# Routing of a mixture of experts moved from a stage of its own into the tiles of the layer before it

## The diff under test

Routing is done tile by tile inside the SoLU slots, and the block `route` is gone.

- PE: `gate` of tile i-1 stands in the middle of `down` of tile i. Two bf16 matmuls of 8 columns, the triangle of ones on the tile's one-hot and ones on the sum of earlier one-hots, give the positions of tile i-2 (`positions`); they stand between the first and second third of the up projection, in columns 8 to 15 of the gate's bank.
- ACT: an exponential of 8 logits after each copy of x2 (`gate_exps`).
- DVE: `pick_expert` (6 operations on 8 columns or one) after `top`; `weight_rows` and `place_rows` (8 operations) between `lnt_lo` and `normalise`, in place of the copy of logits.
- POOL: sends the x2 tile with an indirect DMA straight to its sorted places in `x2_sorted`. Each row carries 512 values, the token's number and its weight (514 columns).
- In attention, POOL makes an empty row and SP fills `x2_sorted` with it, two stores of 128 rows in each of 12 heads, since places without a token must hold a number that is out of bounds.
- In the experts SP loads x and `info` with plain DMAs from `x2_sorted`, between the loads of weights, and POOL only scatters.
- The constants are 104 columns narrower.

```diff
+            if n == 1 and positions is not None:
+                positions(i - 4)
...
+                for i in range(EMPTY * h, min(EMPTY * (h + 1), SLOT_TILES)):
+                    sp.dma_start(x2_dram[P * i:P * (i + 1), :], empty_row[:, :]).then_inc(filled, 16)
+            sp.wait_ge(filled, 16 * SLOT_TILES)
...
-            for i in range(PW - RAW):
-                store(i, i % 2)
-                load(i + RAW)
...
+            def send(i):
+                s = i % 2
+                pool.wait_ge(x2_out, i + 1)
+                pool.wait_ge(weight_step, 2 * (i + 1))
+                pool.wait_ge(place_step, PLACE * (i + 1))
+                Gp.indirect_dma_start(x2_dram, bass.IndirectOffsetOnAxis(ap=place[s][:, 0:1].bitcast(U32), axis=0),
+                                      x2[s][:, :], None, bounds_check=PLACES - 1,
+                                      oob_is_err=False).then_inc(stored[s], 16)
...
+            for i in range(NT):
                 if i >= 3:
                     start.cut_x_low(pool, i, i % 2)
+                if i >= 5:
+                    send(i - 5)
+                if i < PW:
...
+            for i in range(NT - 5, NT):
+                send(i)
...
+            def gate_exps(i):
+                act.wait_ge(neg_done, i + 1)
+                if not below(i, 1):
+                    act.wait_ge(weight_step, 2 * i)
+                nc.scalar.activation(ex[:, :], lg, ACT.Exp, bias=neg_lg[:, 0:1],
+                                     accum_out=total[:, 0:1]).then_inc(ex_done, 1)
...
+            def pick_expert(i):
+                dve.wait_ge(lg_full, i + 1)
+                V.tensor_reduce(top[:, :], lg, AX.X, ALU.max).then_inc(pick, 1)
+                dve.wait_ge(pick, PICK * i + 1)
+                V.scalar_tensor_tensor(ranked[:, :], lg, top[:, 0:1], rank, ALU.is_equal, ALU.mult).then_inc(pick, 1)
...
+            def place_rows(i, s):
+                k = PLACE * i
+                dve.wait_ge(pos_full, i + 1)
+                V.tensor_tensor(mine[:, :], last_pos_ps if below(i, NT) and i == NT - 1 else pos_ps, hot16[:, :], ALU.mult).then_inc(pos_read, 1)
+                V.tensor_tensor(before16[:, :], before16[:, :], hot16[:, :], ALU.add)
...
+            def positions(i):
+                if below(i, 1):
+                    pe.wait_ge(constants, 2)
+                pe.wait_ge(hot_done, i + 1)
+                last = isinstance(i, int) and i == NT - 1
+                if not last:
+                    pe.wait_ge(ex_done, i + 1)
...
+            def load_x(g):
+                b = g % XB
+                if g >= XB:
+                    sp.wait_ge(x_here[b], 16 * (g // XB))
+                    sp.wait_ge(xt_full, g - XB + 1)
+                sp.dma_start(x_in[b][:, :], x2_dram[P * g:P * (g + 1), 0:DM]).then_inc(x_here[b], 16)
```

More of the change, by code:

```diff
@@ new lines, in weight_rows @@
+            def weight_rows(i, s, n):
+                if not below(i, 2):
+                    dve.wait_ge(stored[s], 16 * n)
+                if below(i, 1):
+                    dve.wait_ge(constants, 1)
+                V.tensor_copy(x2[s][:, DM:DM + 1].bitcast(I32), number[:, bass.ts(i, 1)])
+                dve.wait_ge(ex_done, i + 1)
+                V.tensor_scalar(total[:, :], total[:, :], 1e-9, None, ALU.add).then_inc(weight_step, 1)
+                dve.wait_ge(weight_step, 2 * i + 1)
+                V.reciprocal(x2[s][:, DM + 1:DM + 2], total[:, :]).then_inc(weight_step, 1)
@@ L931, in slot @@
                                 lnt_hi[:, :, :], ALU.subtract).then_inc(lnt_lo_done, 1)
-                if not below(i, 2):
-                    logits_out(i - 2)
+                if exists(i + 2) and not below(i, 2):
+                    weight_rows(i - 2, s, n - 1)
+                    place_rows(i - 2, s)
                 if exists(i + 1):
@@ L937, in slot @@
                     start.top(dve, i + 2, s)
+                if not below(i, 1):
+                    pick_expert(i - 1)
+            V.memset(ones16[:, :], 1.0)
+            V.memset(before16[:, :], 0.0)
+            V.tensor_copy(tri16[:, :], tri).then_inc(constants, 1)
             tiles_of(dve, NT, slot)
             for i in range(NT - 2, NT):
-                logits_out(i)
+                weight_rows_of = i % 2
+                if i == NT - 1:
+                    pick_expert(i)
+                weight_rows(i, weight_rows_of, i // 2)
+                place_rows(i, weight_rows_of)
+            for t in range(CT):
+                ins = V.tensor_scalar(held[:, :, t], all_ps, float(min(P * t, cap)), None, ALU.is_gt)
+            ins.then_inc(mask_step, 1)
+            dve.wait_ge(mask_step, 1)
+            V.tensor_tensor(held[:, :, :], held[:, :, :], bits, ALU.mult).then_inc(mask_step, 1)
+            dve.wait_ge(mask_step, 2)
+            V.tensor_reduce(held_sum[:, :], held[:, :, :], AX.XY, ALU.add).then_inc(mask_step, 1)
+            dve.wait_ge(mask_step, 3)
+            V.tensor_copy(mask[:, :], held_sum[:, :])
         @block.tensor
@@ L948, in down @@
                 pe.wait_ge(lnt_lo_done, i + 1)
-                if not (isinstance(i, int) and i == 0):
+                if not below(i, 1):
                     pe.wait_ge(x2_out, i)
@@ L952, in down @@
                 for c in range(FC):
+                    if c == FC // 2 and not below(i, 1):
+                        gate(i - 1)
                     for x, w in ((lnt_hi, 0), (lnt_hi, 1), (lnt_lo, 0)):
```

352 lines of the change are left out of this document (136 added, 216 removed).

## The program it belongs to

```python
# attention over 2 batches, 8 heads, 768 positions, head size 64 -> x of 1536 tokens x 512
h = x @ w_in                                   # SoLU: 512 -> 1024
sm = exp(h - max(h)); sm /= sum(sm) + 1e-9
solu = h * sm
ln = (solu - mean) / sqrt(var + 1e-6) * g_ln
x2 = ln @ w_out                                # 1536 x 512
logits = x2 @ w_gate                           # 8 experts
expert_idx = argmax(logits); gate_w = softmax(logits)[expert_idx]
for i in range(N):                             # positions in order of the tokens, capacity 384
    e = expert_idx[i]
    if counts[e] < capacity:
        disp[e, counts[e]] = x2[i]; pos[i] = counts[e]; counts[e] += 1; keep[i] = True
y = relu(disp @ w1) @ w2                       # for each expert, 512 -> 1024 -> 512
out[i] = gate_w[i] * y[expert_idx[i], pos[i]] if keep[i] else 0
```

## The kernel as it stood

| what | us |
|---|---|
| median of 3 runs | 706.84 (705.65 to 707.66) |
| the profiled execution, whole | 708.04 |
| its span in the profile | 706.3 |
| PE busy | 635.6 (90%) |
| DVE / ACT / POOL busy | 426.8 / 402.8 / 294.4 |

### Its profile

How to read it: one execution, slowest core, us unless ns; L and a number is a source line. 1 busy time by engine, 2 the same in 40 slices (tenths; PEclk the granted TensorE clock), 3 DMA queues, 4 the chain that set the end, 5 groups by cost and what they waited for, 6 DMA issues and landing times. The chain is left out here.

```text
span 706.3 us, 12871 instructions
## 1 busy us (share of the span) xinstructions
PE 635.6 (90%) x4596; PEld 571.8 (81%) x4596; DVE 426.8 (60%) x786; ACT 402.8 (57%) x767; POOL 294.4 (42%) x277
## 2 busy tenths in 40 slices
PE   2999999999999999699999998617998999999993
PEld 1999999999999998588888887516897988887982
DVE  4688888888888885376565464153564426545620
ACT  3588888888988886444645543203544335544520
POOL 4357676568787864295320100011223041241221
PEclk9999999999999999899999999756999999999998
DMA  5666555655546410181200000027666155666210
GB/s 147 158 166 165 137 147 125 159 146 126 143 117 162 117 43 1 31 313 45 78 26 15 31 16 15 30 76 263 206 207 212 63 195 195 235 209 210 99 36 12
DMA packets 37381, 86.11 MB, mean 122 GB/s; under 512 B 6720, under 2 KB 8896, under 8 KB 37315
## 3 DMA queue, kind: packets, MB, share of 16 engines
q1 hardware_dynamic: 33474, 75.78, 37.0%
q0 software_dynamic: 3840, 9.45, 3.8%
HBM read 53.74 MB, written 12.58 MB: 94 GB/s over the span
## 5 line engine op out<-in xcount | busy, mean ns | idle before, releaser
L567 DVE TENSOR_TENSOR p_lo<-lnt_ps,p_hi 128x384 f16<-128x384 f32 x192 | 104.9, 549 | 25.1 <-ACT p_hi L435 25.1
L435 ACT ACTIVATE p_hi<-lnt_ps 128x384 f16<-128x384 f32 x192 | 91.5, 488 | 37.5 <-PE lnt_ps L686 36.9
L562 DVE TENSOR_REDUCE neg_max<-h_ps 128x1 f32<-128x768 f32 x96 | 91.6, 954 | 25.1 <-PE h_ps L675 24.6
L686 PE MATMUL lnt_ps<-consts,p_exp 128*128 128x128 f32 x576 | 94.1, 279 | 2.6 <-DVE p_lo L567 2.4
L675 PE MATMUL h_ps<-KK,QQ 128*128 128x384 f32 x384 | 92.7, 364 | 3.9 <-DMA KK<-mask_rows 3.9
L1273 POOL DMA_INDIRECT out<-x_t,info x24 | 24.3, 1011 | 160.3 <-ACT x_t L1282 124.5
L698 PE MATMUL one_ps<-v_cut,p_hi 128*128 128x192 bf16 x576 | 90.0, 246 | 0.7 <-ACT pv_sb L435 0.7
L459 ACT ACTIVATE p_exp<-h_ps,neg_max 128x768 f32<-128x768 f32 x96 | 86.7, 903 | 5.6 <-DVE neg_max L562 5.6
L699 PE MATMUL one_ps<-v_cut,p_lo 128*128 128x128 bf16 x576 | 87.4, 219 | 0.0
L686 PEld LDWEIGHTS lnt_ps<-consts,p_exp 128*128 128x128 f32 x576 | 70.5, 145 | 11.9 <-issue 6.1
L675 PEld LDWEIGHTS h_ps<-KK,QQ 128*128 128x128 f32 x384 | 64.0, 194 | 4.1 <-issue 4.1
(11 more groups left out here) (226 smaller groups left out, 1691.0 us busy)
## 6 DMA issues: line engine op xcount, KB each, us to landing
w_raw<-in_w SPq DMA_DIRECT2D x40, 512.0 KB, 4.1
x_t<-in_w SPq DMA_DIRECT2D x24, 512.0 KB, 3.7
QQ<-qk_hi SPq DMA_DIRECT2D x32, 192.0 KB, 3.2
KK<-qk_hi SPq DMA_DIRECT2D x32, 192.0 KB, 3.7
qk<-in_qT SPq DMA_DIRECT2D x16, 192.0 KB, 3.7
qk<-in_kT SPq DMA_DIRECT2D x16, 192.0 KB, 4.0
v_raw<-in_v SPq DMA_DIRECT2D x16, 192.0 KB, 2.7
QQ<-qk_lo SPq DMA_DIRECT2D x16, 192.0 KB, 4.2
```

The source lines that it names most:

```text
L435: return nc.scalar.activation(out, in_, ACT.Copy, **kw)
L562: V.tensor_reduce(neg_max[:, g % PB:g % PB + 1], both(s_ps[g % 2]), AX.XY, ALU.max, negate=True).then_inc(max_done, 1)
L567: V.tensor_tensor(p_lo[g % PB][:, TH * i:TH * (i + 1), :], t_ps[i][:, 0:HALF].rearrange("p (k q) -> p k q", q=P), p_hi[g % PB][:, TH * i:T ...
L686: ins = nc.tensor.transpose(t_ps[i][:, P * k:P * (k + 1)], p_exp[g % PX][:, P * kt:P * (kt + 1)], ident)
```

## Timing with the edit

Change in run time: -1.5%.

The changed kernel takes 696.81 us (median of 4 runs, 695.26 to 697.57) against 707.11 for the kernel before in the same comparison: ratio 0.9854, 95% interval 0.9834 to 0.9873. Run twice more it gave 698.78 and 698.93 us, ratios 0.9885 (0.9867 to 0.9904) and 0.9877 (0.9856 to 0.9898). So the gain is 8 to 10 us. The first profiled execution of it lasted 695.26 us with a span of 693.5, 12.8 less than the one of before; this pair alone flatters the change by 3 to 5 us.

What follows compares the result with a forecast made beforehand. PE bounds SoLU slots, with 1.13 us spare in DVE and ACT's chain; the transition leaves PE mostly waiting. 708.04 - 12.0 (transition) + 5.0 (slots) = 701.0, less 1.2 for the median: 699.8 us; range 694.5 to 705.5, forecast's own 698 to 702.

Steps and rivals of the forecast that it cites:

- the likeliest case: The forecast itself: transition 12.0 us shorter, SoLU slots 5.0 us longer, attention and experts zero, giving 699.8 us; chance 0.45.
- Slots, +5.0: SoLU slots: 0.5 us more in each of slots 5 to 9, 1.3 in slots 2 to 4, part hidden; 5.0 us in all.
- term of 0.45 for PE: PE's SoLU slot: two small matmuls at 0.12 us each and two breaks at about 0.1, making the slot 13.7 us.
- Transition, 16.3 us from the last copy: Between SoLU and experts: first expert matmul 16.3 us after the last x2 copy; with the later copy 17.35 against 29.35.
- The gate in the down projection, 1.05: End of SoLU: tile 10's gate inside the last down projection delays the last x2 copy, 1.05 us with refilling PE.
- Attention, 0: Attention: 24 empty-row stores on SP fit its idle time, cost zero; at most 7 us if they held up moves.
- Experts, 0: Experts: x loads move to SP's queue behind waits for weights, each issued nearly an expert ahead; cost zero.
- Cheap slots: Rival on SoLU slots: they cost almost nothing, 1.5 us, with transition gain 12, giving 696.3 us; chance 0.25.
- Poor transition: Rival: transition gains only 8 us through slow last send, late x or PE's mask read; slots 5, 703.8 us; chance 0.15.
- The slower rival: Rival: DVE and ACT's chain bounds every SoLU slot at 14.7 us, 14 us in ten slots, giving 708.8; chance 0.10.
- Early slots of 14.5: Sign: early SoLU slots last 14.5 us by the starts of `lnt_hi`.
- Slots of 13.7: Sign: SoLU slots last 13.7 us by the starts of `lnt_hi`; staying at 13.3 would mean a wrong forecast.

## Review

### Why the prediction was right, point by point

Forecast 699.8 us, three medians of 696.8 to 698.9; the likeliest case held, for the most part by the mechanism given, in part by luck. The forecast put SoLU and the transition together at -7.0 us and all else at nothing. In the three profiles they gave -6.8, -5.8 and -3.7, the last two with more of the lower clock at the end of SoLU. Another 4.3 us came from the experts and the tail, which stood in no term. Without them the medians would be 701.1 to 703.2, still in the range, but two of the three past the 698 to 702 of the forecast itself.

- **Slots, +5.0.** +4.8 in the first profile. It is made up otherwise. The plain slots cost 0.08 each and not 0.5, and the casting ones 2.0, 1.4 and 1.4 and not 1.3; the last three, 12.63, 13.42 and 12.56, add nothing together. The term of 0.45 for PE was mis-sized: its turns come every 13.41 to 13.43 us, so small matmuls and breaks cost 0.15. The chain of DVE and ACT was taken as 13.65 and is 13.36: of ACT's 0.35 for the exponential 0.13 is left, since it starts before the copy's end and its read overlaps too (393.14 to `lnt_hi` at 393.38). That L104 is held beside POOL, and that this would now be paid, was the step on which the term rested, and the root written as a scalar showed it. I took its stall as the 0.98 of before; it was 1.66 in the first casting slot and 1.3 in the other two. `send` on POOL stands ahead of the subtraction and pushes it 1 us later; with the send behind it, L104 is free. That DMA was in the list of what POOL does, and not in the sum.
- **Transition, 16.3 us from the last copy.** 18.6 to 19.1. Exponential, positions and start of the turn 0.9 (1.0); turn, copy and gate 3.2 (2.4), because the gate ran at the lower clock, 1.88 us for what took 1.06 before; pick 0.8 (0.8); sum and place 1.6 (1.75); place to x load 5.5 (3.35), and 5.8 and 6.1 in the other two profiles; load to turn 3.2 (3.0); turn to up 3.4 (4.0). The failed step is the last send: I took 2.8 to landing, 0.2 for waits and 0.35 for the barrier. That left out the 0.98 of the instruction itself and most of the 0.9 from DVE's end to POOL's start, and barrier and scatter of the landing come to 0.6 to 1.3.
- **The gate in the down projection, 1.05.** Right in kind: undone, the last slot is 2.0 us shorter, and 1.2 to 1.7 of it come back in the transition. That it costs the last slot twice the 1.05 was not in the sum.
- **Attention, 0.** Within the scatter of 2.5 us of the start, and doubling the stores cost nothing that can be told.
- **Experts, 0.** Wrong, in favour: 2.3 us in the experts, of which the one late gather is 1.8, and 2.0 behind them. I argued that each load is issued an expert ahead, which holds for the new ones; I did not ask whether the old gathers were ever late, and the earlier trace rows with POOL's list would have told: the gather of tile 8 stood behind a scatter. The tail was in no term.
- **Rivals.** Cheap slots: true of the plain ones, not of the casting ones. Poor transition: it had 4 us of the gain missing, and 2.3 to 2.8 are, but not for its reasons. The last send landed in some 3 us and not in the gather's 5.1, and from load to turn took 3.2 us where 3.0 were given. The slower rival, DVE and ACT as the bound of every slot, came true in place but not in price: the chain is what `lnt_hi` waits for in the changed kernel's slots, yet at 13.36 in the plain ones and not at 14.7.
- **The signs named beforehand.** Early slots of 14.5 (14.66, one 15.25), the sum of one-hots longer than 0.2 us (0.35) and the last send some 7 us behind the last copy (7.4) came as named. Slots of 13.7 didn't: the plain ones all but stayed. Attention's end moved by 1.65 us in the first profile, more than the 1 us that was to mean a wrong forecast; the repeats moved it to both sides.

### What to carry to other kernels

Before adding work to a chain, list the stalls that now hide in its slack: they turn into cost at the moment the slack is used. Rewriting the stalled operation in the kernel before shows whether the stall can be removed, even where the time doesn't change. When a small DMA or copy joins an engine's list, shift everything behind it and look again at what it now lies beside. When a transfer is replaced, look for where the old one was late, and count a DMA's issue, its landing and the way to the issuing engine as three terms.

### What the runs showed of the hardware

- A one-element DVE operation with two tensors in SBUF waited for the end of a running POOL cast or subtraction of weights, 0.46 to 1.66 us; written with per-row scalars it took 0.27 us beside the same. The SBUF to SBUF normalisation of 1024 columns with one tensor is held by the subtraction too: 1.35 to 2.60 us for 0.81, ending 0.55 to 0.56 us after it.
- The stretch behind the last scatter was 4.5 to 4.6 us with 36 indirect DMAs in a program and 6.6 to 6.7 with 48 and 60, in kernels that have gathers in the experts; number and gathers weren't told apart.
- In two kernels whose tiles of the experts lay elsewhere in SBUF, a down projection (24 matmuls of 512 columns) took 5.60 us in every expert, and in the others 5.44 in every second one; the cause is open.
